# Router logits from extra value columns in a fused top-k attention and mixture-of-experts kernel

## The chip, the cores and the metric

The kernel runs on one core of a Trainium2 chip. The metric is the device time of one launch in microseconds (us). Five engines work side by side, each with its own queue of instructions in order: TensorE (PE; its weight loads are shown as PEld), VectorE (DVE), ScalarE (ACT), GpSimd (POOL) and SyncE (SP), which here issues DMAs. They are ordered against each other only by semaphores that the program counts by hand.

## What is computed

Attention over 2 x 8 heads of 576 tokens and width 64, in which each query keeps only its 32 largest scores, followed by a mixture of 8 experts with one expert per token and a capacity of 288.

```
scores = q @ k.T / 8;  mask = scores >= 32nd largest of the row
attn   = exp(scores - max) where mask, else 0;  attn /= sum(attn) + 1e-9
x      = attn @ v, the 8 heads of a token side by side    # 1152 x 512
logits = x @ w_gate                                        # 1152 x 8
expert = argmax(logits); gate = softmax(logits)[expert]
token i goes to the next free place of its expert, if that is < 288
out[i] = gate * (relu(x[i] @ w1[expert]) @ w2[expert]), else 0
```

All arrays are float32.

## The kernel before

**Pairs and tiles.** The 16 heads are taken as 8 pairs; pairs 0 to 3 are batch 0 and 4 to 7 batch 1. A pair has 9 tiles of up to 128 query rows (`TILES`): 4 full ones of each head, and one (number 4, `FULL`) that holds the 64 rows left of both. There are 72 tiles (`ALL`).

**The steps.** PE and ACT each run one loop over steps s = 0 to 97. In step s PE makes scores (`qk_heads`, in even steps of a pair two tiles at once; `qk_tail`), at s % 9 = 6 it also transposes q and k of the next pair (`load_and_transpose`, L563), then transposes the probabilities of tile s-25 (`transpose_probs`, L627), and then multiplies tile s-26 by the values (`weighted_values`, L656). ACT in step s does `excess` for tile s-22 (L948), copies one score tile to SBUF (L922), does the exponential of tile s-24 (L954) and copies the transposed probabilities of tile s-25 (`copy_pT`, L961). Both queues are strictly in this order. All transposes of the attention go into one PSUM tile, `ps_t`; whoever writes it waits for ACT's copy of what stood there. Scores alternate in `ps_s`; value sums collect in `ps_o`, one bank per head, 65 columns a tile: 64 values and a column of ones in `v_aug`, which gives the divisor.

**DVE** walks over groups of 3 tiles (m = 0 to 23): candidates by maxima of 8 (L1059), bounds, the search below them (L1105), the mark for POOL (L1124). At the end of a pair, and for the last two pairs at the end of each group, a check is made: `find_bad` writes a flag, SP moves it into one row (`gather_bad`, L325), and `count_bad` (L1139) reads it in the next group. `normalise(g, h)` divides the value sums of head h of pair g: `den` (L1187), `rden` (L1189), `x` (L1193). It is called at m = 3g+8 and 3g+9, for pair 5 at groups 22 and 23, for pairs 6 and 7 after the loop.

**POOL** does for each tile `push_down` (L471), released by DVE's mark, and `mask` (L476), which ACT's exponential waits for. The masks stand in its queue behind the push-downs of DVE's newest group.

**SP** issues every load in one fixed order. `load_qk(g)` waits for the transposes of pair g-1, `load_v(g)` until the value products of pair g-2 are done, `gather_bad(i)` for the flag.

**The router.** A chunk is 128 columns of x, one pair. `TURNED` gives the tile after whose value product a chunk is transposed (`transpose_x`, L671), tiles 18, 27, 36, 45, 52, 58 and 67; ACT copies it (`copy_xT`, L967) and one step later PE multiplies it by the gate weights (`logits`, L684) into free columns of `ps_o`, or of `ps_s` from chunk 4 on. DVE adds up the chunks (`add_logits`). The last chunk follows the last value product, between the placements of batch 0 (`place_first_batch`, L743). Then `choose_experts(1)` takes the maximum (L1212) and marks the experts, PE counts ranks (L694, L696), `assign_slots(1)` makes each token's place, `mark_slots(1)` (L1290) marks those of the first expert, and PE places batch 1's tokens for it (L743). After that PE runs the experts (L866, L884, L841) to the end.

Of the kernel before, what the change touches and what calls it, by code (L numbers as in the profile page):

```python
# [23 lines left out]
def routed_topk_attention_moe(nc, q, k, v, w_gate, w1, w2, out, capacity):  # L24
# [20 lines left out]
    TURNED = {TILES * 2: 0, TILES * 3: 1, TILES * 4: 2, TILES * 5: 3, TILES * 6 - 2: 4, TILES * 6 + FULL: 5, TILES * 7 + FULL: 6}  # L45
    SPARE = FULL * (D + 1) + P
# [16 lines left out]
    PITCH = DM + 4  # L63
# [12 lines left out]
    with ctx:  # L76
# [8 lines left out]
        k_nat = sb("k_nat", [P, TT, 2, D])  # L85
        v_aug = sb("v_aug", [P, 2, TT, 2, P])
# [26 lines left out]
        xT = sb("xT", [P, 2, TT * P])  # L113
# [8 lines left out]
        wg = sb("wg", [P, CH, E])  # L122
        w2_sb = sb("w2_sb", [P, 2, FH, DM])
        r_log = sb("r_log", [P, B, TT, E])
        r_max = sb("r_max", [P, TT])
# [32 lines left out]
        def carve(n):  # L158
# [18 lines left out]
        o_slots = [ps_o[:, h, 0:TT * (D + 1)].rearrange("p (t d) -> p t d", t=TT) for h in range(2)]  # L177

        XR = ps_s[:, 1].rearrange("p h s -> p (h s)")
        LOG = [ps_o[:, 0, SPARE + n % 2 * TT * E:SPARE + (n % 2 + 1) * TT * E].rearrange("p (t e) -> p t e", t=TT)  # L180
               for n in range(CH)]
        LOG += [ps_s[:, 0, 0, n * TT * E:(n + 1) * TT * E].rearrange("p (t e) -> p t e", t=TT) for n in range(CH)]
# [8 lines left out]
        qk_loaded = sem("qk_loaded")  # L191
        v_loaded = [sem("v_loaded0"), sem("v_loaded1")]
# [23 lines left out]
        xr_in_psum = sem("xr_in_psum")  # L216
        xr_copied = sem("xr_copied")
        logits_done = sem("logits_done")
        log_read = sem("log_read")
# [83 lines left out]
        def _(sp):  # L303
# [26 lines left out]
            load_v(1)  # L330
            load_qk(1)
            sp.dma_start(wg[:, :, :], w_gate.rearrange("(c p) e -> p c e", p=P)).then_inc(wg_loaded, 16)
# [19 lines left out]
            load_qk(6)  # L352
            fill(8, 12)
            gather_bad(3)
            load_v(3)
            load_qk(7)
            fill(12, 16)
            gather_bad(4)
            load_v(4)
# [9 lines left out]
            for i in range(8, CHECKS - 1):  # L369
                gather_bad(i)  # L370
            load_v(7)
            gather_bad(CHECKS - 1)
# [185 lines left out]
        def _(pe):  # L558
# [9 lines left out]
            def load_and_transpose(g, transposed):  # L568
# [47 lines left out]
            def transpose_probs(n, naturals):  # L616
                pe.wait_ge(exp_ready, n + 1)
                turned = sum(1 for at_tile, c in TURNED.items() if at_tile <= n - 2 and c < CH)
                if turned > 0:
                    pe.wait_ge(xr_copied, turned)  # L620
# [10 lines left out]
            def weighted_values(n):  # L631
                g, t = divmod(n, TILES)
                pe.wait_ge(pT_copied, n + 1)
                if t == 0:

                    pe.wait_ge(v_loaded[g % 2], VLOADS * (g // 2 + 1))
                    if g > 0:
                        pe.wait_ge(x_ready, 2 * g - 1)
# [3 lines left out]
                for h in heads_of(t):  # L642
                    for c in range(TT):
# [3 lines left out]
                        if t != FULL:  # L647
                            r = t if t < FULL else t - FULL - 1
                            width = D + 1 if h == 1 and r == FULL - 1 else P
                            dst = ps_o[:, h, r * (D + 1):r * (D + 1) + width]  # L650
                            lhs = src[0:keys, c * P:(c + 1) * P]
                        else:
                            width = P
                            dst = ps_o[0:TAIL, h, FULL * (D + 1):FULL * (D + 1) + P]
# [4 lines left out]
            def transpose_x(n, transposed):  # L659

                b, c = divmod(n, CH)
                pe.wait_ge(x_ready, 2 * (n + 1))
                if n < CH:
                    pe.wait_ge(pT_copied, transposed)
                else:
# [249 lines left out]
        def _(act):  # L915
# [58 lines left out]
            for s in range(ALL + LEAD + 4):  # L974
# [12 lines left out]
                if turned >= CH:  # L987
                    copy_xT(turned)
# [410 lines left out]
```

## Time and profile before

| | |
|---|---|
| Median of 3 runs | 468.6 us (467.25 to 469.59) |
| Profiled execution | 468.17 us |
| its span | 466.4 us |
| mean granted clock of TensorE | 0.988 |
| PE busy | 424.5 us (91%), 2753 instructions |
| DVE busy | 285.9 us (61%), 1393 |
| ACT busy | 241.8 us (52%), 428 |
| POOL busy | 239.7 us (51%), 229 |

The page of the profile shows the span in 40 slices of 11.7 us. The digits are tenths of busy time:

```profile
PE   2986768989899899899899999999999999999993
DVE  2599799999999999999899853501011122021210
ACT  2233358888878878798688894032312121222320
POOL 4054459889888798898899675031001010120310
```

The attention fills the first 25 slices, to about 292 us, the router part of one, and the experts the rest. Times below are from the start of the span. "Idle before <- releaser" says how long an engine stood before an instruction and what ended that.

### The profile page before, as it was taken

How to read it: one execution, taken by the hardware profiler on the slowest of the kernel's cores; microseconds unless marked ns; L12 is line 12 of the kernel's file. 1: busy time of each engine (PE TensorE's matmuls, PEld its weight loads, DVE VectorE, ACT ScalarE, POOL GpSimd, SP SyncE). 2: the span in 40 equal slices, each digit the busy share in tenths (PEclk: the TensorE clock that was granted, in tenths of full speed). 3: DMA queues.
4: the chain of work that ended last, by engine and by line, in shares of the span. 5: the costliest groups of instructions: out<-in, count | busy, mean ns of one | idle time of the engine just before them, and what ended most of it. 6: DMA issues, size and time to landing. Idle time of an engine off the chain costs nothing. (4 is left out here: it accounts for less than half of the span.)

```text
span 466.4 us, 8667 instructions
## 1 busy us (share of the span) xinstructions
PE 424.5 (91%) x2753; PEld 348.8 (75%) x2753; DVE 285.9 (61%) x1393; ACT 241.8 (52%) x428; POOL 239.7 (51%) x229
## 2 busy tenths in 40 slices
PE   2986768989899899899899999999999999999993
PEld 1653336767687777687788888786999999999771
DVE  2599799999999999999899853501011122021210
ACT  2233358888878878798688894032312121222320
POOL 4054459889888798898899675031001010120310
PEclk9999999999989999999899999999999999999998
DMA  4220205024041134021200105759999785867500
GB/s 101 53 48 5 51 1 142 3 47 107 21 138 28 28 116 116 1 70 49 94 1 2 27 3 201 262 183 366 324 319 335 275 288 193 273 222 236 191 22 19
DMA packets 53538, 57.85 MB, mean 124 GB/s; under 512 B 34286, under 2 KB 34286, under 8 KB 53488
## 3 DMA queue, kind: packets, MB, share of 16 engines
q1 hardware_dynamic: 51344, 52.51, 36.5%
q0 software_dynamic: 2144, 4.73, 2.8%
q8 instruction: 24, 0.39, 0.4%
q14 instruction: 26, 0.21, 0.2%
HBM read 45.39 MB, written 13.79 MB: 127 GB/s over the span
## 5 line engine op out<-in xcount | busy, mean ns | idle before, releaser
L471 POOL TENSOR_TENSOR rest<-below,scores 128x576 f32<-128x576 f32 x69 | 96.1, 1409 | 49.7 <-DVE below L1124 49.7
L656 PE MATMUL ps_o<-v_aug,pT 128*128 128x128 f32 (+5 forms) x800 | 118.2, 287 | 0.0
L656 PEld LDWEIGHTS ps_o<-v_aug,pT 128*128 128x128 f32 (+3 forms) x800 | 99.7, 183 | 13.4 <-issue 6.1
L476 POOL TENSOR_TENSOR probs<-scores,probs 128x576 f32<-128x576 f32 x72 | 101.0, 1418 | 2.8 <-ACT probs L948 2.8
L1059 DVE MAX8 cand<-scores 128x8 f32<-128x96 f32 x432 | 72.5, 243 | 13.8 <-ACT scores L922 13.8
L1025 ACT ACTIVATE scores<-ps_s 128x288 f32<-128x288 f32 x64 | 26.3, 411 | 104.0 <-PE ps_s L866 104.0
L922 ACT ACTIVATE scores<-ps_s 128x576 f32<-128x576 f32 x72 | 46.2, 648 | 44.2 <-PE ps_s L600 26.7
L866 PE MATMUL ps_s<-scores 128*128 128x192 f32 (+3 forms) x448 | 66.5, 306 | 0.0
L866 PEld LDWEIGHTS ps_s<-scores 128*128 128x128 f32 x448 | 64.4, 191 | 1.0 <-issue 0.7
L627 PE MATMUL ps_t<-ident,probs 128*128 128x128 f32 (+1 forms) x360 | 56.4, 289 | 8.8 <-issue 2.4
L539 POOL DMA_INDIRECT out_dram<-yo,numbers x15 | 13.7, 916 | 96.0 <-DVE yo L1358 94.5
L954 ACT ACTIVATE probs<-probs,nmax 128x576 f32<-128x576 f32 x72 | 55.4, 770 | 5.6 <-POOL probs L476 5.6
L948 ACT ACTIVATE probs<-scores,edge 128x576 f32<-128x576 f32 x72 | 55.6, 773 | 0.4
L627 PEld LDWEIGHTS ps_t<-ident,probs 128*128 128x128 f32 (+1 forms) x360 | 37.3, 138 | 23.9 <-issue 18.5
L600 PE MATMUL ps_s<-kT,qT 64*128 64x288 f32 x224 | 45.7, 507 | 9.9 <-ACT scores L922 9.9
L961 ACT ACTIVATE pT<-ps_t 128x640 f32<-128x640 f32 x72 | 50.3, 698 | 8.7 <-PE ps_t L627 8.7
L1124 DVE TENSOR_SCALAR_CACHE_REDUCE below<-scores,tops 128x576 f32<-128x576 f32 x72 | 54.3, 803 | 0.0
L1353 DVE COPY scores<-ps_s 128x288 f32<-128x288 f32 x20 | 9.2, 458 | 68.4 <-PE ps_s L884 68.4
L884 PE MATMUL ps_s<-scores,w_sb 128*128 128x192 f32 (+2 forms) x320 | 50.6, 319 | 0.0
L1105 DVE MAX8 next<-rest 128x8 f32<-128x576 f32 x72 | 49.5, 743 | 0.0
L884 PEld LDWEIGHTS ps_s<-scores,w_sb 128*128 128x128 f32 x320 | 49.4, 190 | 0.1
L600 PEld LDWEIGHTS ps_s<-kT,qT 64*128 64x128 f32 x224 | 26.9, 226 | 20.6 <-ACT scores L922 13.2
(129 smaller groups left out, 397.7 us busy)
## 6 DMA issues: line engine op xcount, KB each, us to landing
w_sb<-in_moe_w_dram SPq DMA_DIRECT2D x9, 2048.0 KB, 13.2
scores<-in_moe_w_dram SPq DMA_DIRECT2D x7, 2048.0 KB, 10.3
dispatched<-empty SPq DMA_DIRECT2D x18, 257.0 KB, 4.1
scores<-dispatched SPq DMA_DIRECT2D x21, 192.8 KB, 3.5
out_dram<-empty SPq DMA_DIRECT2D x9, 256.0 KB, 2.8
q_nat<-in_q_dram SPq DMA_DIRECT2D x16, 128.0 KB, 2.3
k_nat<-in_k_dram SPq DMA_DIRECT2D x16, 128.0 KB, 2.4
v_aug<-in_v_dram SPq DMA_DIRECT2D x16, 128.0 KB, 2.4
```

The source lines that it names most:

```text
L471: nc.gpsimd.tensor_tensor(rest[:, n % 3, :], below[:, n % 3, :], score_tile(n), ALU.mult).then_inc(rest_ready, 1)
L476: nc.gpsimd.tensor_tensor(probs[:, n % PROBS, :], score_tile(n), probs[:, n % PROBS, :], ALU.subtract).then_inc(masked_ready, 1)
L600: last = nc.tensor.matmul(ps_s[:, h, half, 0:HALF], qT[h * D:(h + 1) * D, g % 2, r * P:(r + 1) * P], kT[h * D:(h + 1) * D, g % 2, keys], s ...
L627: last = nc.tensor.transpose(ps_t[0:keys, c * P:(c + 1) * P], src[:, c * P:c * P + keys], ident[:, :])
L656: last = nc.tensor.matmul(dst, lhs, v_aug[0:keys, g % 2, c, h, 0:width], start=(c == 0), stop=(c == TT - 1))
L866: last = nc.tensor.matmul(dst, weights[:, c, f * P:(f + 1) * P], xdT[:, c, 0:width], start=(c == 0), stop=(c == CH - 1))
L884: last = nc.tensor.matmul(dst, w2_sb[:, parity, f, d * P:(d + 1) * P], hT[:, f, 0:width], start=(f == 0), stop=(f == FH - 1))
L948: nc.scalar.activation(probs[:, n % PROBS, :], score_tile(n), ACT.Relu, bias=edge[:, g % 2, t:t + 1], scale=-BIG).then_inc(excess_ready, 1)
L954: nc.scalar.activation(probs[:, n % PROBS, :], probs[:, n % PROBS, :], ACT.Exp, bias=nmax[:, g % 2, t:t + 1]).then_inc(exp_ready, 1)
L961: nc.scalar.activation(pT[:, n % 2, :], ps_t[:, 0:TT * P], ACT.Copy).then_inc(pT_copied, 1)
L1059: last = add(nc.vector.max(cand[:, j, c * 8:c * 8 + 8], part))
L1124: nc.vector.tensor_scalar(below[:, j, :], score_tile(n), tops[:, g % 2, t, FIRST - 1:FIRST], 0.0, ALU.is_lt, ALU.add, accum_out=count[:, g ...
```

## The change

The logits of a token are a sum over heads of (probabilities times values) times gate weights. The changed kernel multiplies values by gate weights first. For each pair PE transposes the pair's values (loaded a second time, into `v_nat`) into `ps_t`, ACT copies them (`copy_vT`), PE multiplies them by the pair's gate weights, laid out so that each head has 8 columns of its own (`vote_values`, also into `ps_t`), and ACT copies the result into columns 64 to 71 of `v_aug` (`copy_votes`). The value products then give 73 columns a tile: values, votes, divisor. `normalise` scales values and votes together and adds the votes to `r_log`. For the last head of each batch only the votes are scaled first, and the values later (`scale_last_head`): for batch 0 at once, for batch 1 after `choose_experts(1)`. `transpose_x`, `copy_xT`, `logits` and `add_logits` are gone.

The new steps stand at s = 20 for pair 0 and at s = 9g+22 for pair g: PE transposes the values at the end of step s and makes the votes at the end of step s+1; ACT copies the values at the start of step s+1 and the votes at the start of step s+2. The next `transpose_probs` waits for each copy. On SP there are a load of the values for every pair, which waits for the transposes of the pair before, a second DMA for the gate weights, and another order: the loads of v stand earlier against the gathers.

```diff
-    TURNED = {TILES * 2: 0, TILES * 3: 1, TILES * 4: 2, TILES * 5: 3, TILES * 6 - 2: 4, TILES * 6 + FULL: 5, TILES * 7 + FULL: 6}
+    TURNED = {2 * TILES + 2: 0}
+    TURNED.update({TILES * (g - 1) + LEAD + TILES: g for g in range(1, PAIRS)})
+    WIDE = D + E
...
+            def load_v_nat(g):
+                if g > 0:
+                    sp.wait_ge(vT_in_psum, g)
+                load_heads(g, v_h, v_nat, v_nat_loaded)
...
             load_qk(4)
+            load_v_nat(1)
             fill(0, 4)
             gather_bad(1)
             load_qk(5)
+            load_v(2)
+            load_v_nat(2)
             fill(4, 8)
             gather_bad(2)
-            load_v(2)
...
-            load_v(5)
             fill(20, 22)
             gather_bad(6)
-            fill(22, 24)
+            load_v(6)
+            load_v_nat(6)
             gather_bad(7)
-            load_v(6)
-            fill(24, 27)
...
-            def transpose_probs(n, naturals):
+            def transpose_probs(n, naturals, step):
                 pe.wait_ge(exp_ready, n + 1)
...
+                turned = sum(1 for at_step in TURNED if at_step < step)
+                voted = sum(1 for at_step in TURNED if at_step < step - 1)
+                pe.wait_ge(vT_copied, turned)
+                pe.wait_ge(votes_ready, voted)
...
+            def transpose_values(g, transposed, naturals):
+
+                pe.wait_ge(v_nat_loaded, VLOADS * (g + 1))
+                pe.wait_ge(nat_copied, 2 * naturals)
+                if transposed > 0:
                     pe.wait_ge(pT_copied, transposed)
                 for t in range(TT):
                     rows = P if t < FULL else TAIL
+                    last = nc.tensor.transpose(ps_t[:, t * P:t * P + rows],
+                                               v_nat[0:rows, t, :, :].rearrange("p h d -> p (h d)"), ident[0:rows, 0:rows])
+                last.then_inc(vT_in_psum, 1)
+
+            def vote_values(g, transposed):
+
+                pe.wait_ge(vT_copied, g + 1)
+                if g == 0:
+                    pe.wait_ge(wg_loaded, 32)
+                if transposed > 0:
+                    pe.wait_ge(pT_copied, transposed)
                 for t in range(TT):
                     rows = P if t < FULL else TAIL
+                    last = nc.tensor.matmul(ps_t[0:rows, t * 2 * E:(t + 1) * 2 * E], vT[:, t * P:t * P + rows],
+                                            wg[:, g % PAIRS_PER_B].rearrange("p h e -> p (h e)"), start=True, stop=True)
+                last.then_inc(votes_in_psum, 1)
...
+                if s - 1 in TURNED:
+                    vote_values(TURNED[s - 1], max(0, s - LEAD - 2))
+                if s in TURNED:
+                    transpose_values(TURNED[s], max(0, s - LEAD - 2), naturals)
...
+            carry_ranks()
             pe.wait_ge(hot_placed, TT)
-            place_first_batch(0, 4)
-            transpose_x(2 * CH - 1, ALL)
-            place_first_batch(4, 7)
-            logits(2 * CH - 1)
-            carry_ranks()
-            place_first_batch(7, 13)
+            place_first_batch(0, 10)
             router_ranks(1)
-            place_first_batch(13, CH * TT)
+            place_first_batch(10, CH * TT)
...
+            def copy_vT(g):
+                act.wait_ge(vT_in_psum, g + 1)
+                if g > 0:
+                    act.wait_ge(votes_in_psum, g)
+                nc.scalar.activation(vT[:, :], ps_t[:, 0:TT * P], ACT.Copy).then_inc(vT_copied, 1)
+
+            def copy_votes(g):
+                act.wait_ge(votes_in_psum, g + 1)
+                nc.scalar.activation(v_aug[:, g % 2, :, :, D:WIDE],
+                                     ps_t[:, 0:TT * 2 * E].rearrange("p (t h e) -> p t h e", t=TT, h=2),
+                                     ACT.Copy).then_inc(votes_ready, 1)
...
+                if s - 2 in TURNED:
+                    copy_votes(TURNED[s - 2])
+                if s - 1 in TURNED:
+                    copy_vT(TURNED[s - 1])
                 if 0 <= p < ALL:
                     excess(p)
...
+                scale_head(h, col, WIDE)
+                dve.wait_ge(x_ready, n + 1)
+                add_votes(b, n, x[:, :, col + D:col + WIDE])
...
             normalise(PAIRS - 1, 1)
             choose_experts(1)
+            scale_last_head(1)
             assign_slots(1)
```

## Rows read from the trace of the kernel before

**Rows 1.** By stretch: PE, PEld, DVE, ACT, POOL busy (count), PEclk, DMA, GB/s
```profile
131.00:229.00 98.00, 92.92 (x690) 74.46 (x688) 94.69 (x492) 79.53 (x131) 83.58 (x73) 1.00 0.22 63
...
256.00:292.24 36.24, 36.11 (x276) 30.83 (x274) 22.36 (x61) 26.79 (x47) 23.20 (x23) 1.00 0.26 83
292.24:301.45 9.21, 8.35 (x67) 7.05 (x67) 4.95 (x28) 0.94 (x2) 0.00 (x0) 1.00 0.89 296
```

**Rows 2.** The chain that ended last at the router: start us, us, what
```profile
292.24 1.09 PE ps_t L743 x8
...
295.02 1.16 PE ps_s L684 x10
...
296.44 0.21 DVE r_max L1212
...
301.45 0.60 PE ps_t L743 x3
```

**Rows 3.** Timeline, start us, us, engine: value products and the division that reads them
```profile
192.38 1.37 PE L656 MATMUL ps_o<-v_aug,pT 128*128 128x65 f32 x10
...
196.70 0.14 DVE L1187 TENSOR_SCALAR den<-ps_o 128x5 f32<-128x5 f32 x1
...
219.47 1.37 PE L656 MATMUL ps_o<-v_aug,pT 128*128 128x65 f32 x10
```

**Rows 4.** The timeline of PE: the transposition that opens the full stretch
```profile
255.65 0.74 PE L627 MATMUL ps_t<-ident,probs 128*128 128x128 f32 x5 [0.69 <-ACT pT L961]
```

**Rows 5.** Costliest groups by line: busy us, mean ns of one | idle before
```profile
L1193 DVE TENSOR_TENSOR x<-ps_o,rden 128x320 f32<-128x320 f32 x16 | 7.8, 489 | 0.4
```

**Rows 6.** The timeline of PE: five transpositions of probabilities around the first chunk
```profile
134.07 0.76 PE L627 MATMUL ps_t<-ident,probs 128*128 128x128 f32 x5
...
138.03 0.76 PE L627 MATMUL ps_t<-ident,probs 128*128 128x128 f32 x5
...
141.23 0.77 PE L627 MATMUL ps_t<-ident,probs 128*128 128x128 f32 x5
...
144.21 0.77 PE L627 MATMUL ps_t<-ident,probs 128*128 128x128 f32 x5
...
146.37 0.74 PE L627 MATMUL ps_t<-ident,probs 128*128 128x128 f32 x5
```

**Rows 7.** The timeline of PE: a chunk whose copy no score matmul hides
```profile
224.01 0.83 PE L671 MATMUL ps_t<-ident,x 128*128 128x128 f32 x5
225.68 0.73 PE L627 MATMUL ps_t<-ident,probs 128*128 128x128 f32 x5 [0.84 <-issue]
```

**Rows 8.** The timeline of ACT: first and last operation of one step
```profile
121.08 0.77 ACT L948 ACTIVATE probs<-scores,edge 128x576 f32<-128x576 f32 x1
...
122.94 0.70 ACT L961 ACTIVATE pT<-ps_t 128x640 f32<-128x640 f32 x1
```

**Rows 9.** The timeline of PE: k's transposes and the transposition after them
```profile
125.88 0.86 PE L563 MATMUL ps_t<-ident,k_nat 128*128 128x128 f32 x5 [0.74 <-ACT qT L927]
127.52 1.30 PE L627 MATMUL ps_t<-ident,probs 128*128 128x128 f32 x5 [0.79 <-issue]
```

**Rows 10.** The timeline of PE before the first probabilities
```profile
60.81 2.29 PE L600 MATMUL ps_s<-kT,qT 64*128 64x288 f32 x8 [1.27 <-ACT scores L922]
...
67.27 1.41 PE L563 MATMUL ps_t<-ident,q_nat 128*128 128x128 f32 x5
```

**Rows 11.** The timeline of SP's queue and DVE around gather 7
```profile
225.62 0.52 SPq L325 DMA_DIRECT2D bad_row<-bad  x1
226.18 0.59 SPq L307 DMA_DIRECT2D v_aug<-in_v_dram  x1
...
229.16 0.28 DVE L1139 TENSOR_REDUCE worst<-bad_row 1x1 int32<-1x128 f32 x1 [1.64 <-DMA bad_row<-bad]
```

**Rows 12.** Busy time by stretch, columns as in rows 1: the two stretches with less clock
```profile
126.00:131.00 5.00, 4.21 (x20) 3.60 (x20) 4.93 (x33) 3.45 (x6) 4.97 (x4) 0.66 0.38 85
...
229.00:234.00 5.00, 4.27 (x21) 3.81 (x22) 4.69 (x32) 3.95 (x6) 5.00 (x5) 0.66 0.54 187
```

More of the change, by code:

```diff
@@ L176, in routed_topk_attention_moe @@
         ps_o = ctx.enter_context(nc.psum_tensor("ps_o", [P, 2, 512], F32))
[L177 to L182, printed above, removed]
+        o_slots = [ps_o[:, h, 0:TT * (WIDE + 1)].rearrange("p (t d) -> p t d", t=TT) for h in range(2)]
         RANK = ps_s[:, 0, 1, 0:(TT + 1) * E].rearrange("p (t e) -> p t e", t=TT + 1)
@@ L330, in _ @@
             load_v(1)
+            load_v_nat(0)
             load_qk(1)
-            sp.dma_start(wg[:, :, :], w_gate.rearrange("(c p) e -> p c e", p=P)).then_inc(wg_loaded, 16)
+            sp.wait_ge(wg_clean, 1)
+            for h in range(2):
+                sp.dma_start(wg[h * D:(h + 1) * D, :, h, :],
+                             w_gate.rearrange("(c h d) e -> h d c e", h=2, d=D)[h]).then_inc(wg_loaded, 16)
             load_qk(2)
@@ L348, in _ @@
             load_qk(5)
+            load_v(2)
+            load_v_nat(2)
             fill(4, 8)
             gather_bad(2)
-            load_v(2)
             load_qk(6)
+            load_v(3)
+            load_v_nat(3)
             fill(8, 12)
             gather_bad(3)
-            load_v(3)
             load_qk(7)
+            load_v(4)
+            load_v_nat(4)
             fill(12, 16)
             gather_bad(4)
-            load_v(4)
+            load_v(5)
+            load_v_nat(5)
             fill(16, 20)
             gather_bad(5)
-            load_v(5)
             fill(20, 22)
             gather_bad(6)
-            fill(22, 24)
+            load_v(6)
+            load_v_nat(6)
             gather_bad(7)
-            load_v(6)
-            fill(24, 27)
-            for i in range(8, CHECKS - 1):
-                gather_bad(i)
+            fill(22, 27)
+            gather_bad(8)
+            gather_bad(9)
             load_v(7)
-            gather_bad(CHECKS - 1)
+            load_v_nat(7)
+            gather_bad(10)
+            gather_bad(11)
             def load_w1(k, e):
@@ L566, in transpose_nat, with load_and_transpose @@
                 last.then_inc(qkT_in_psum, 1)
-            def load_and_transpose(g, transposed):
+            def load_and_transpose(g, transposed, step):
+                turned = sum(1 for at_step in TURNED if at_step < step - 1)
+                if turned > 0:
+                    pe.wait_ge(votes_ready, turned)
                 pe.wait_ge(qk_loaded, LOADS * (g + 1))
@@ L648, in weighted_values @@
                             r = t if t < FULL else t - FULL - 1
-                            width = D + 1 if h == 1 and r == FULL - 1 else P
-                            dst = ps_o[:, h, r * (D + 1):r * (D + 1) + width]
+                            width = WIDE + 1 if h == 1 and r == FULL - 1 else P
+                            dst = ps_o[:, h, r * (WIDE + 1):r * (WIDE + 1) + width]
                             lhs = src[0:keys, c * P:(c + 1) * P]
@@ L653, in weighted_values @@
                             width = P
[L654 removed]
+                            dst = ps_o[0:TAIL, h, FULL * (WIDE + 1):FULL * (WIDE + 1) + P]
                             lhs = src[0:keys, c * P + h * TAIL:c * P + (h + 1) * TAIL]
@@ L1168, in recheck @@
                 dve.sem_inc(thr_checked, 1)
[L1170 to L1178 removed]
             def normalise(g, h):
[L1182 removed]
+                b, pair = divmod(g, PAIRS_PER_B)
+                col = b * PITCH + pair * 2 * D + h * D
+                ends = pair == PAIRS_PER_B - 1 and h == 1
                 dve.wait_ge(pv_done, TILES * g + (FULL + 1 if h == 0 else TILES))
```

109 lines of the change are left out of this document (38 added, 71 removed).

## The prediction

> **What bounds the kernel now.** I read the table by stretch first. From 131 to 229 us TensorE (PE) is busy 92.9 of 98.0 us and VectorE (DVE) 94.7 of 98.0; from 256 to 292 PE alone is full (36.1 of 36.2 us) and DVE is at 22.4; between 292.24 and 301.45 neither is full [rows 1]. So the attention has two engines with almost no room, its drain has one, and the router between attention and experts is a chain of small steps. The chain of work that ended last shows that router: after the last value product at 292.24 us PE transposes the last chunk, multiplies it by the gate weights, and only at 296.44 us does DVE take the first maximum over logits; the second batch's tokens are placed for the first expert from 301.45 [rows 2]. From there to the end the experts run on PE and the change doesn't touch them.
>
> Then I asked who follows whom in the attention. DVE's last division of pair 3 starts at 196.70 us; the value products that it reads ended at 192.38 + 1.37 = 193.75 [rows 3]. So DVE has only some 3.0 us of slack against PE there: if PE falls further behind than that, DVE stands still in `normalise`, and all that DVE releases stands with it. In the other direction, PE's transposition at 255.65 us, where the pure PE stretch begins, came after 0.69 us of waiting for a copy of ScalarE (ACT) [rows 4]; by the code that copy's tile has gone through POOL's mask, which stands in POOL's queue behind `push_down` of DVE's newest group. What holds DVE up therefore arrives at 255.65 almost undiminished.
>
> **The router's end.** Removed from the path: four steps of PE and ACT between 292.24 and DVE's maximum at 296.44, 4.20 us [rows 2]. In their place DVE does two small operations for the divisor, one product of 40 columns and one sum of 40 columns, each priced as the maximum over the same 40 columns, 0.21 with 0.02 between: 0.95 us with the start. Gain 3.25. The last head's full scaling now stands between `choose_experts` and `assign_slots`, 0.49 us [rows 5] and 0.02. Net gain 2.75 us. PE's side of it, twenty placements of 0.27 us (eight instructions are four of them, 1.09) [rows 2], takes 5.4 us and still fits beneath the 6.5 that are left.
>
> **The drain after 255.65.** Two chunk transpositions (0.8 each [rows 7]) with their logits (1.16 each [rows 2]) leave it: 4.0 us. Pair 7's value transposition, its votes and their waits come in, 3.3 us (worked out below). Net gain 0.7 us.
>
> **PE in the attention.** The arithmetic per pair is the same: five transposes and five small matmuls. What differs is where they stand.
> - The old chunk: the interval between two probability transpositions that holds the chunk's transposes is 3.96 us against 2.98 without, the one that holds the logits 3.20 against 2.16: 2.0 us a chunk [rows 6]. ACT's copy was hidden by score matmuls, and the logits had a place of their own in PSUM.
> - The new one: everything goes through `ps_t`. The values are transposed at the end of a step 9g+22, and the next step has no score matmuls. Where that happened before, the next transposition came 1.67 us after the start of the transposes [rows 7], not 0.8. The votes then wait for `copy_pT` of the tile just transposed. ACT, which begins the step with the values' copy, needs from its first operation to the end of `copy_pT` 122.94 + 0.70 - 121.08 = 2.56 us [rows 8]; PE is through with its 2.16 us sooner, so it stands about 0.4. Then the votes, 1.2. The votes' copy (80 elements a partition; I take 0.25 us) is covered by the score matmuls of step 9g+24. Sum 1.67 + 0.4 + 1.2 = 3.3 us, and I take 3.45 with the handshakes. The ends for this: 2.0 (all hidden as before) and 4.2 (both waits a whole copy).
> - The two waits of the next pair's q and k transposes, 0.74 and 0.79 us [rows 9], stay.
> - Pair 0's votes come at step 20, before 61 us, where PE's matmuls still take about twice as long (five transposes 1.41 us). PE had 1.27 us idle there [rows 10]. Transposes 1.41, wait 0.74, votes 2.4 make 4.55, less the idle time 3.3 us, and all later steps of PE and ACT move by it, since they are one loop. Bounds: nothing, if the loop had other slack, and 4.6.
>
> By the value products that end pair 3 PE has done four new groups (pairs 1 to 4) and has been rid of two old ones: 3.3 + 4 x 3.45 - 2 x 2.0 = 13.1, less 0.3 of waiting that it no longer does: 12.8 us later than before.
>
> **DVE.** Each `normalise` gets eight more columns (40 more of 360 elements, about 0.04 us of its 0.49) and one sum that waits for it (0.21, and some 0.05 of lost overlap): 0.3 us, sixteen times, less the chunk sums taken out (0.2 or less each). Alone this would be some 3.3 us to the end of the attention; but while DVE waits for PE it is hidden. At pair 3's last division DVE is 12.8 - 3.0 = 9.8 us late, and 0.8 later come to it before check 7.
>
> **SP.** `load_v(6)` and the new `load_v_nat(6)` now stand ahead of `gather_bad(7)`. In the profile gather 7 went out at 225.62 and DVE, which needs it, got on at 229.16 after 1.64 us of waiting [rows 11]. `load_v(6)` waits for pair 4's value products, which ended at 219.47 + 1.37 = 220.8 [rows 3] and come 12.8 + 3.45 - 2.0 = 14.2 later, at 235.0; eight issues of 0.59 [rows 11] make 239.7, while the check's result is there at 225.6 + 10.6 = 236.2. DVE waits some 3 us more: 13.6 us late, 14.2 with the two divisions that follow. Bounds 0 and 4. The earlier gathers keep about a microsecond of margin each.
>
> **The sum.** PE could make good a part of its delay after step 72, where no scores are left; DVE's can't be made good. So 255.65 moves by 14.2. Then -0.7 and -2.75: +10.8 us. The profiled execution took 468.17 us (a span of 466.4 and 1.8 around it), 0.4 below the median of 468.6. 468.2 + 10.8 = 479.0 us.
>
> **A rule about the clock.** From 126 to 131 us the granted clock is 0.66 on average, so part of it is at the lower of the two levels (1.2 GHz), and the same from 229 to 234 [rows 12]; each costs 5 x 0.34 = 1.7 us. The first begins right after the two q/k waits, and the transposition in it takes 1.30 us where others take 0.77 [rows 6, 9]. The Trainium skill ("TensorE: Matmul & The Clock Gate", "A second HAM failure mode: psum-queue depth-cycling") says that an engine which idles briefly between groups of matmuls, as a PSUM buffer is handed round, can swing between the two clocks. That speaks against this change, which adds two such waits right ahead of those of q and k. By that rule the clock would fall in each of the four pairs that load q and k after 77 us, and the time would be that of rival 1 or more; the trace agrees once, while two such steps between 131 and 229 us kept 1.00 [rows 1].
>
> **Rivals.**
> 1. More low-clock stretches: three more of 1.7 us, each felt by DVE: 484 us. For: the new waits stand next to those ahead of the stretch at 126. Against: the two q/k steps that kept the full clock. 0.15.
> 2. The waits are mostly covered: each new group costs about the old 2.0 us and pair 0's is felt. PE is then 7 us late, DVE 4.3 at pair 3, the gather adds 2: 470 to 472 us. For: PE is not busy in 5.1 of the 98 us [rows 1]. 0.14.
> 3. The other side: pair 0's votes fall wholly in PE's idle time and the groups cost what the old ones did. Then PE's delay stays under DVE's 3.0 us of slack, which is the point that decides; DVE keeps its own pace, and only its sums count. The drain gains 2 and the router 2.75; DVE loses 1.5 (if the sums overlap) to 3.3: 465.0 to 466.7 us. Against it: the step after 9g+22 has nothing in front of the transposition. Faster 0.09, within the noise 0.09 (with cases between 2 and 3).
> 4. That the logits don't come out of the attention's own sums, so that the waits at 292 to 296 remain: nothing in the code leaves one there; 0.02, with 482 us.
>
> **How the numbers follow.** The main case, 475 to 483 us, has 0.51. Slower by over 0.5% (about what a measurement of this kernel can tell from no change) are the main case and rivals 1, 2 and 4: 0.82. The range reaches from the lower edge of rival 2 to rival 1 with one stretch more and the upper bounds of the groups: 469.5 to 487.
>
> **What would show it.** Right: PE idle before the probability transposition after each value transposition, about 0.85 us; PE idle before the votes, 0.4; DVE waiting for `ps_o` in `normalise` of pairs 0 to 3, 1.5 to 3 us each; DVE waiting longer for gather 7; the 255.65 step near 270; from the last value product to DVE's maximum about 1 us, to the second placement 6.5. Wrong: DVE without waits for `ps_o`, or the first probability transposition where it was. The prediction fails most easily at pair 0's 3.3 us and at the 3.0 us of slack, since both enter whole.

## The result and the profile after

The changed kernel took 482.0 us in the median of 4 runs (477.7 to 488.1), the kernel before 469.1 beside it (467.3 to 470.9, 4 runs): a ratio of 1.0245 with a 95% interval of 1.016 to 1.033, slower by 11.5 us. Ratios, here and below, leave out executions over 1.5% above the fastest of their kernel (here the 488.1), medians and ranges don't, so the two can differ by some us. The forecast was 479.0 and slower.

The profiled execution took 481.6 us with a span of 479.9; the span before was 466.4. The attributions in this section are differences of these two. First what the engines did, then the same stretch of the attention as in [rows 1] (columns as there) and three short ones that belong to [rows 12]:

```profile
PE 427.4 (89%) x2753; PEld 350.0 (73%) x2753; DVE 294.7 (61%) x1406; ACT 244.0 (51%) x436; POOL 239.9 (50%) x229
...
126.00:131.00 5.00, 3.70 (x31) 3.11 (x28) 4.90 (x27) 3.17 (x5) 5.00 (x5) 1.00 0.00 0
131.00:229.00 98.00, 88.32 (x625) 69.95 (x624) 90.92 (x464) 76.44 (x126) 76.45 (x66) 0.97 0.26 69
169.00:173.00 4.00, 4.00 (x20) 3.55 (x21) 3.80 (x22) 2.92 (x5) 4.00 (x4) 0.57 0.53 119
...
255.00:262.00 7.00, 5.79 (x33) 5.02 (x32) 6.79 (x33) 5.25 (x10) 5.56 (x5) 0.76 0.00 0
```

Between 131 and 229 us PE lost 4.6 us of busy time against [rows 1] and DVE 3.8. Both wait more. The attention has three stretches with less clock now, where the kernel before has the two of [rows 12]: from 134 to 140 us (0.72), from 169 to 173 (0.57) and within 255 to 262 (0.76); each costs about 1.7 us.

The timeline of PE has, in every pair from 1 on, the group that the forecast described: transposes of the values, 0.84 us of idle time, the probabilities, value products, 0.46 us of waiting, the votes.

```profile
159.00 0.83 PE L690 MATMUL ps_t<-ident,v_nat 128*128 128x128 f32 x5
160.68 0.74 PE L649 MATMUL ps_t<-ident,probs 128*128 128x128 f32 x5 [0.84 <-issue]
161.25 1.47 PE L679 MATMUL ps_o<-v_aug,pT 128*128 128x128 f32 x10
163.19 1.25 PE L703 MATMUL ps_t<-wg,vT 128*128 128x16 f32 x10 [0.46 <-ACT pT L976]
164.37 1.24 PE L621 MATMUL ps_s<-kT,qT 64*128 64x288 f32 x8
```

The two waits are 1.30 us. The whole group, read between two transpositions on either side of it: 12.10 us (190.33 to 202.43, with q's and k's transposes) where the kernel before has 8.51 (181.29 to 189.80), so 3.59 us. The list of PE's waits gathers them (us in total, times, longest); the first had 2.4 before, the second didn't exist:

```profile
PE ps_t L649 <- issue: 6.8, 9, 0.8
PE ps_t L703 <- ACT pT L976: 3.0, 6, 0.7
```

On DVE the second division of pairs 0, 1 and 2 waits for the value products, and the checks' gathers are waited for in more places than the one in [rows 11] (these are numbers 4 and 7):

```profile
107.59 0.16 DVE L1198 TENSOR_SCALAR den<-ps_o 128x5 f32<-128x5 f32 x1 [0.94 <-PE ps_o L679]
...
141.01 0.17 DVE L1198 TENSOR_SCALAR den<-ps_o 128x5 f32<-128x5 f32 x1 [1.13 <-PE ps_o L679]
...
174.49 0.16 DVE L1198 TENSOR_SCALAR den<-ps_o 128x5 f32<-128x5 f32 x1 [1.69 <-PE ps_o L679]
...
186.67 0.27 DVE L1158 TENSOR_REDUCE worst<-bad_row 1x1 int32<-1x128 f32 x1 [1.99 <-DMA bad_row<-bad]
...
241.84 0.27 DVE L1158 TENSOR_REDUCE worst<-bad_row 1x1 int32<-1x128 f32 x1 [2.20 <-DMA bad_row<-bad]
```

At the other end, the transposition of [rows 4] and the router of [rows 2]:

```profile
271.14 0.74 PE L649 MATMUL ps_t<-ident,probs 128*128 128x128 f32 x5 [0.70 <-ACT pT L976]
...
307.45 0.16 DVE L1198 TENSOR_SCALAR den<-ps_o 128x5 f32<-128x5 f32 x1 [4.54 <-PE ps_o L679]
308.11 0.20 DVE L1224 TENSOR_TENSOR r_log<-r_log,r_part 128x40 f32<-128x40 f32 x1
308.34 0.20 DVE L1243 TENSOR_REDUCE r_max<-r_log 128x5 f32<-128x40 f32 x1
...
314.12 1.05 PE L762 MATMUL ps_t<-scores,x 128*128 128x128 f32 x7 [0.43 <-DVE scores L1321]
```

So the 13.5 us by which the span grew are +15.5 up to the transposition of 271.14 (255.65 before), -0.3 in the drain from there to the last value product's end at 307.41 (36.3 us; before 292.24 - 255.65 = 36.6), -2.5 from there to the second batch's placements (6.7 us against 9.2), and +0.8 in the experts.

The surprise is in the costliest groups by line. The sums of eight columns, priced at 0.21 us, took 0.74 us each:

```profile
L1224 DVE TENSOR_TENSOR r_log<-r_log,x 128x40 f32<-128x40 f32 x12 | 8.9, 739 | 0.4
L1213 DVE TENSOR_TENSOR x<-ps_o,rden 128x360 f32<-128x360 f32 x14 | 7.5, 533 | 0.5
L1222 DVE COPY r_log<-x 128x40 f32<-128x40 f32 x2 | 0.4, 195 | 0.1
```

### The profile page after: what moved, and what is told of

It is laid out like the page before. It is cut to its first block and busy times, and to the rows that moved or that the text cites. A ratio compares the mean times of both kernels' runs of the same rounds, so it can differ in the third digit from the quotient of the medians.

```text
span 479.9 us, 8768 instructions
## 1 busy us (share of the span) xinstructions
PE 427.4 (89%) x2753; PEld 350.0 (73%) x2753; DVE 294.7 (61%) x1406; ACT 244.0 (51%) x436; POOL 239.9 (50%) x229
## 5 line engine op out<-in xcount | busy, mean ns | idle before, releaser
L679 PEld LDWEIGHTS ps_o<-v_aug,pT 128*128 128x128 f32 (+3 forms) x800 | 100.7, 184 | 13.6 <-issue 6.4
L494 POOL TENSOR_TENSOR probs<-scores,probs 128x576 f32<-128x576 f32 x72 | 101.0, 1415 | 12.2 <-ACT probs L963 12.1
L557 POOL DMA_INDIRECT out_dram<-yo,numbers x15 | 13.8, 918 | 96.2 <-DVE yo L1389 94.7
L621 PE MATMUL ps_s<-kT,qT 64*128 64x288 f32 x224 | 44.1, 498 | 8.7 <-ACT scores L937 8.7
L621 PEld LDWEIGHTS ps_s<-kT,qT 64*128 64x128 f32 x224 | 25.5, 220 | 18.5 <-ACT scores L937 10.7
```

The source lines that it names most:

```text
L494: nc.gpsimd.tensor_tensor(probs[:, n % PROBS, :], score_tile(n), probs[:, n % PROBS, :], ALU.subtract).then_inc(masked_ready, 1)
L621: last = nc.tensor.matmul(ps_s[:, h, half, 0:HALF], qT[h * D:(h + 1) * D, g % 2, r * P:(r + 1) * P], kT[h * D:(h + 1) * D, g % 2, keys], s ...
L679: last = nc.tensor.matmul(dst, lhs, v_aug[0:keys, g % 2, c, h, 0:width], start=(c == 0), stop=(c == TT - 1))
```

## The experiments

Three theories were to be told apart. **H**: PE's hand-overs through `ps_t` set the delay, and DVE waits for PE. **D**: DVE's own new work sets it. **Q**: the gathers, behind SP's value loads, set it. After the fifth run D got a mechanism, **P**: a DVE operation with both inputs in SBUF stands still until POOL's operation in hand ends.

**1. The votes apart.**

```
+        VOTES = ps_o[:, 1, SPARE:SPARE + TT * 2 * E]     # free columns of ps_o's second bank
 vote_values:      - pe.wait_ge(pT_copied, transposed)     matmuls and ACT's copy use VOTES, not ps_t
 transpose_probs, load_and_transpose:      - pe.wait_ge(votes_ready, ...)
```

> The changed kernel with the votes written into free columns of the second bank of ps_o, so that they don't wait for the copy of the probabilities before them and the next transposition doesn't wait for the votes' copy; everything else as changed. If the hand-overs in ps_t are the cost: PE's 0.46 us before the votes of pairs 1 to 5 and the 0.48 after those of pairs 6 and 7 are gone, the value products that end pair 3 come 4 x 0.46 = 1.8 us earlier than the changed kernel's 206.4, and the time falls by 1.5 to 2.5 us to about 479.5. If DVE's own added sums are the cost, PE's earlier work changes nothing: 481.5. If SP's order is the cost: the loads of v go out 1.8 us earlier, so also about 1.8 less; the second run of this set tells these two apart.

475.9 us (475.2 to 480.0, 4 runs) beside 469.0; ratio 1.0185 (1.013 to 1.024). Of DVE's three waits for value products in the divisions one was left, 0.51 us. The medians say 6.1 us less than the changed kernel, the ratios 2.8; the intervals overlap, so the size is loose. H and Q had both forecast a gain of about 2 us and D none, so it speaks against D, and that loosely.

**2. Gathers first.** Each `gather_bad` moves ahead of the value loads that stood before it in SP's queue.

> The changed kernel with each gather of a check issued ahead of the loads of v, as in the kernel before, instead of behind them; nothing else. DVE waited in the changed kernel for gathers 3, 4, 5 and 7 for 0.57, 1.99, 0.70 and 2.20 us, in the kernel before only for gather 7, 1.64. If SP's order is the cost, all of the 3.8 us more is gained: about 478. If PE's lateness is the cost, DVE only waits at the divisions of pairs 2 and 3 for what it no longer waits at the gathers, and only what follows pair 3 is gained: 0.6 to 2 us, about 480.5. If DVE's sums are: 3.8, as with SP.

479.1 us (475.9 to 483.6, 5 runs); ratio 1.0214 (1.018 to 1.025), not told apart from the changed kernel, and it doesn't tell the forecast of Q (478) from that of H (480.5). From check 2 on the gathers' waits are gone but for 0.73 and 0.53 us. DVE waits for the value products instead. The profiled execution was the longest of the five, with a span of 481.8:

```profile
110.19 0.16 DVE L1198 TENSOR_SCALAR den<-ps_o 128x5 f32<-128x5 f32 x1 [2.08 <-PE ps_o L679]
...
146.37 0.16 DVE L1198 TENSOR_SCALAR den<-ps_o 128x5 f32<-128x5 f32 x1 [3.94 <-PE ps_o L679]
...
180.95 0.16 DVE L1198 TENSOR_SCALAR den<-ps_o 128x5 f32<-128x5 f32 x1 [3.72 <-PE ps_o L679]
```

That the edit moved the waiting there is not shown, for PE was late in this execution by things that the edit doesn't touch. Pair 0's votes took 2.22 us (1.28 in the changed kernel), so that the first transposition of probabilities started at 75.00 us instead of 72.80, and from 134 to 152 us the granted clock was 0.53. By the code the `v` loads, behind which the gathers stood, wait for PE, so the gathers' waits can be PE's delay under another name; whether they are is left to runs 3 and 7.

**3. The late division.** DVE's second `normalise` of pairs 0 to 4 goes behind the bounds and the search of its group.

> The changed kernel with the second head's division of pairs 0 to 4 moved behind the bounds and the search of the same group, some 5 us later in DVE's queue; no work is added or left out. If DVE is held by PE at these divisions, the waits of 0.94, 1.13 and 1.69 us for ps_o vanish, DVE gets that much ahead until a gather behind the loads of v (which wait for PE) holds it again: the time falls by 1 to 3 us, about 480, and the waits for gathers grow. If DVE's own sums are the cost, the 3.8 us of waits for ps_o are DVE idle time regained: 478. If SP's order alone is, nothing: 481.5.

481.9 us (477.0 to 485.3, 4 runs); ratio 1.0201 (1.016 to 1.025). No wait for value products is left in the moved divisions, but DVE waits 1.99, 2.56 and 4.67 us for gathers 3, 4 and 7 (0.57, 1.99 and 2.20 in the changed kernel), and once PE waits 3.5 us for a division. The profiled execution was the longest here too, but its first transposition of probabilities (72.92 us) and its first stretches with less clock (around 136 and 171 us) are those of the changed kernel. Check 7 comes at 243.66 us, in the changed kernel at 241.84. So the waiting moved from the value products to the gathers, and up to there nothing was gained by choosing where DVE waits. The times can't tell the two kernels apart.

**4. The sums doubled.**

```
+  nc.vector.tensor_tensor(r_again[:, :, :], votes, votes, ALU.add).then_inc(again, 1)
+  dve.wait_ge(again, n + 1)      # in add_votes, ahead of the sum
```

> The changed kernel with one more DVE operation of 40 columns, with its wait, beside each sum of votes: about 0.23 us for each of 16 heads, 2.8 us to the end of pair 5, 3.7 in all. The result is the same. If DVE's own sums bind, the time rises by 2.8 to 3.5 us: 485. If PE binds up to pair 3, the operations of its 8 heads fall into DVE's waits and only the later ones are felt: 0.5 to 1.5 us more, 482.5.

485.4 us (483.6 to 489.0, 4 runs); ratio 1.0384 (1.033 to 1.044): 3.3 us over the changed kernel by the medians, 6.5 by the ratios. I first read that as sums that show whole. The groups by line say otherwise: the added operations took 9.9 us, and the old ones, now directly behind them, 1.14 us each instead of 0.74:

```profile
L1228 DVE TENSOR_TENSOR r_log<-r_log,x 128x40 f32<-128x40 f32 x12 | 13.7, 1141 | 0.4
L1223 DVE TENSOR_TENSOR r_again<-x 128x40 f32<-128x40 f32 x14 | 9.0, 646 | 0.5
```

Some 15 us were added to DVE, of which a quarter to a half shows.

**5. The sums in the kernel before.**

```
 normalise, behind the division:
+  dve.wait_ge(x_ready, n + 1)
+  dve.wait_ge(again, n)
+  nc.vector.tensor_tensor(r_again[:, :, :], x[:, :, col:col + E], x[:, :, col + E:col + 2 * E], ALU.add).then_inc(again, 1)
```

> The DVE part of the change alone, in the kernel before: every head's division is followed by one more addition of eight columns per query tile (40 elements wide, waiting for the division as the changed kernel's own sums do); the result is not used, and nothing is added to PE, ACT or the DMA queues. Theory H (PE's hand-overs set the pace up to pair 3 and DVE has 3.0 us of slack there): 468.7 to 470.5, at most 1.5 us over the kernel before (469.0). Theory D (DVE's own chain binds as much as PE's, as the doubled sums suggested): 16 additions of 0.23 us show nearly whole, 472 to 473. Both theories forecast that the chain router end stays 4.2 us.

474.9 us (473.2 to 475.5, 4 runs) beside 467.7; ratio 1.0134 (1.009 to 1.018): +6.3 us, more than either theory gave, with nothing added to PE. The 16 additions took 8.6 us (199 to 1134 ns each).

**6. The same operation with an input in PSUM.**

```
 normalise, ahead of the division:
+  dve.wait_ge(again, n)
+  nc.vector.tensor_tensor(r_again[:, :, :], o_slots[h][:, :, 0:E], <rden over E columns>, ALU.mult).then_inc(again, 1)
```

> The kernel before with one more DVE operation per head, as in the run with sums in before (474.9 us, 16 additions of 537 ns in the mean, 199 to 1134), with the same 40 columns, but one of its two inputs in PSUM (the value products) and the other in SBUF (the divisor), just ahead of the division; its result is not used. Theory P (a DVE operation with both inputs in SBUF stands still until GpSimd's operation in hand has ended; one with an input in PSUM does not): every one takes 0.20 us, and with some 0.03 around it that is 12 x 0.23 = 2.8 us in the attention's part that DVE paces, 3.7 at most: 470.3 to 471.7. Rival: any small operation more costs DVE half a microsecond there: 474 to 475.5, with durations as before of 0.2 to 1.1 us.

468.9 us (468.3 to 473.4, 11 runs) beside 468.1; ratio 1.0011 (0.999 to 1.004): no measurable difference, and less than the 470.3 to 471.7 that P had forecast. The rival that any small operation more costs half a microsecond (474 to 475.5) falls. All sixteen took 189 to 201 ns. The timelines of both, from the divisor to the next work of the group (run 5 first, then this one):

```profile
107.20 0.49 DVE L1195 TENSOR_TENSOR x<-ps_o,rden 128x320 f32<-128x320 f32 x1
107.72 0.46 DVE L1200 TENSOR_TENSOR r_again<-x 128x40 f32<-128x40 f32 x1
108.10 0.42 DVE L1081 MAX8 tops<-cand 128x8 f32<-128x48 f32 x3
```

```profile
106.63 0.20 DVE L1196 TENSOR_TENSOR r_again<-ps_o,rden 128x40 f32<-128x40 f32 x1
106.75 0.48 DVE L1198 TENSOR_TENSOR x<-ps_o,rden 128x320 f32<-128x320 f32 x1
107.15 0.42 DVE L1081 MAX8 tops<-cand 128x8 f32<-128x48 f32 x3
```

Operations of DVE overlap by about 0.08 us unless one waits for the other. From the start of the divisor to `tops` a head takes 1.30 us in run 5 (106.80 to 108.10), 0.92 here (106.23 to 107.15) and 0.80 in the kernel before. So a sum that waits and has both inputs in SBUF costs 0.5 us; the same columns out of PSUM cost 0.12. The two runs differ in place and in the wait for the division as well as in the memory; of the 0.38 us between them 0.26 are the longer operation (0.46 against 0.20), the rest is the overlap lost to waiting.

**7. The values' copy covered**, on top of run 1.

```
-    TURNED.update({TILES * (g - 1) + LEAD + TILES: g for g in range(1, PAIRS)})
+    TURNED.update({TILES * g + LEAD - 1: g for g in range(1, PAIRS)})     # next step has score matmuls
+    # pairs 6 and 7: transposed into ps_s[:, 1], no probabilities wait for that copy
```

> The kernel with the votes apart (475.9) with one more edit: the values' transposes of pairs 1 to 5 go at the end of a step that is followed by score matmuls, so that ACT's copy of them runs behind those; those of pairs 6 and 7, for which no scores are left, go into the scores' second slot in PSUM, which is free by then, so that the probabilities' transposition does not wait for their copy at all. Theory H: PE loses the 0.84 us before the transposition seven times, 5.9 us, of which 4.2 lie ahead of pair 5; the time falls to 470 to 473. Theory D (DVE's own work sets the pace): PE's gain turns into waiting, 475 to 477. Theory Q (SP's order and the gathers set it): also 475 to 477, with the waits for the gathers longer instead.

471.7 us (470.5 to 472.5, 10 runs); ratio 1.0062 (1.004 to 1.009). PE's timeline has the same work as above without its two waits:

```profile
152.11 0.86 PE L694 MATMUL ps_t<-ident,v_nat 128*128 128x128 f32 x5
152.70 1.29 PE L623 MATMUL ps_s<-kT,qT 64*128 64x288 f32 x8
153.92 0.76 PE L649 MATMUL ps_t<-ident,probs 128*128 128x128 f32 x5
154.52 1.47 PE L680 MATMUL ps_o<-v_aug,pT 128*128 128x128 f32 x10
155.92 1.28 PE L707 MATMUL ps_o<-wg,vT 128*128 128x16 f32 x10
157.14 0.77 PE L649 MATMUL ps_t<-ident,probs 128*128 128x128 f32 x5
```

Runs 1 and 7 together take the ratio from 1.0245 to 1.0062: 8.6 us by the ratios, 10.3 by the medians. Removed were the two rows of PE's waits shown above, 9.8 us. H holds in the main. Q falls: SP's order is still that of the changed kernel, and Q had forecast 475 to 477. Not all of the gain need be PE's, though: twelve sums of DVE took 8.9 us in the changed kernel's profile and 4.9 in this one (739 and 409 ns each), with POOL's operations at other moments beside them. What was left, DVE's checks 2 to 5 at 117.6, 149.0, 179.9 and 211.7 us, is the pace of run 5 (117.5, 148.6, 179.4, 211.7), in which PE has none of the new work.

**8. Nine sums on GpSimd.** They follow POOL's own work for the group, and DVE's next division waits for them, since it overwrites their columns.

> The changed kernel with nine of the sixteen additions of votes (heads 0 to 6, 8 and 9) taken from DVE and given to GpSimd, which does them behind its own work for the same group; nothing changes on PE, ACT or SP. Theory H: DVE waits for PE anyway, so it only waits longer: 481 to 482.5 against 482.0. Theory D: nine times 0.3 us are gone from the binding chain, 478.8 to 479.8. If GpSimd's small additions hold back its push-downs, it comes out at 482.5 to 485 and the rows of DVE waiting for rest grow.

494.7 us (491.4 to 500.3, 4 runs); ratio 1.056 (1.046 to 1.066), slower than all the rest. The sum itself takes 0.2 us on POOL, but DVE waits for it 22 us in all:

```profile
111.05 0.21 POOL L500 COPY r_log<-x 128x40 f32<-128x40 f32 x1
```

```profile
111.37 0.53 DVE L1233 TENSOR_TENSOR x<-ps_o,rden 128x360 f32<-128x360 f32 x1 [4.62 <-POOL r_log L500]
```

I had allowed for delayed push-downs and overlooked this: head 1's division comes before POOL has finished the group in which head 0's was made. It says nothing for or against D. **Runs 1, 7 and 8 together** gave 493.5 us (ratio 1.052, 1.047 to 1.057); the edit on GpSimd is the same, and its waits hide what the other two return.

> Votes apart, the values' copy covered and nine of the sums on GpSimd, together. If PE and DVE bind in turn (H and D both hold in part), neither alone returns the loss but both together do: 466 to 470, near the kernel before (469.0), since its router end is 2.7 us shorter and its drain as long. If PE alone binds: 470 to 473, as with the copy covered. If DVE alone binds: 472 to 476. PE still has 2.1 to 2.6 us more work per pair (values' transposes and votes) than the kernel before in all pairs but those that had a chunk.

**9. The parts kept**: the changed kernel without an addition of two SBUF inputs in the main part.

```
 normalise:
+  nc.vector.tensor_tensor(r_parts[:, :, :, r], o_slots[h][:, :, D:WIDE], <rden over E>, ALU.mult).then_inc(log_ready, 1)
-  scale_head(h, col, WIDE), then add_votes(b, n, ...)
+  scale_head(h, col, D)
 once a batch:
+  nc.vector.reduce_sum(r_log[:, b], r_parts[...], AX.X)     # batch 1: its first seven heads, the last one added
```

> The changed kernel (482.0) with another form of the sums: each head's eight columns are divided by one operation of their own out of PSUM (0.20 us) into a place of their own, and one reduction per batch adds them up; no addition with both inputs in SBUF is left in the main part. PE, ACT, SP and GpSimd are as in the changed kernel. Theory P says that this takes 0.64 + 0.04 - 0.20 = 0.48 us from DVE per head. If DVE alone set the pace: 475 to 476. If PE's hand-overs alone did: 481 to 482.5. Both in part, as the earlier runs say: 477.5 to 480, with DVE's waits for the value products in the divisions longer than the 0.9, 1.1 and 1.7 us of the changed kernel.

478.8 us (477.3 to 480.1, 4 runs); ratio 1.020 (1.015 to 1.025): 3.2 us less by the medians and 2.2 by the ratios, with intervals that overlap, where DVE's busy time fell by 6.8 (294.7 to 287.9). DVE waits longer for the value products at the same three places, where it waited 0.94, 1.13 and 1.69 us:

```profile
108.99 0.16 DVE L1198 TENSOR_SCALAR den<-ps_o 128x5 f32<-128x5 f32 x1 [1.66 <-PE ps_o L679]
...
142.41 0.16 DVE L1198 TENSOR_SCALAR den<-ps_o 128x5 f32<-128x5 f32 x1 [1.95 <-PE ps_o L679]
...
175.89 0.16 DVE L1198 TENSOR_SCALAR den<-ps_o 128x5 f32<-128x5 f32 x1 [2.61 <-PE ps_o L679]
```

Part of that is this execution's own: pair 0's votes took 2.22 us, and PE's first transposition of probabilities started at 74.69 us against 72.80 in the changed kernel.

**10. All of it:** votes apart, copy covered, parts kept; and **11.** the same with the gathers first.

> Votes apart, the values' copy covered (471.7 together) and the sums in the form that doesn't meet GpSimd. There DVE ran at the pace of the kernel before with sums (its checks at 117.6, 149.0, 179.9 and 211.7 us against 117.5, 148.6, 179.4 and 211.7), so DVE sets that pace, and 0.48 us less per head shows: theory P with DVE as the bound, 12 x 0.48 = 5.8 us less, 466 to 467.5, under the kernel before. If PE takes over (it has 2 us of work more per pair without a chunk): 468 to 470. If P is wrong: 471 to 472.5.

> The same with SP's order of the run gathers first: each gather issued ahead of the value loads. In the kernel with the copy covered DVE waited 0.3 to 0.9 us for seven of its gathers, 4.3 us in all. If DVE is held by those as well: 1 to 3 us under the kernel without this edit, 464 to 466.5. If the waits move to the value products, as they did in gathers first: within 1 us of it.

468.5 us (466.2 to 472.2, 12 runs), ratio 1.0001 (0.997 to 1.003), and 468.3 us (466.6 to 469.7, 12 runs), ratio 0.9996 (0.997 to 1.002). Neither can be told from the kernel before; SP's order is worth nothing measurable here. The first lies where the forecast had put it if PE takes over (468 to 470), not at the 466 to 467.5 of DVE as the only bound. In the stretch of [rows 1] it has both engines as full as before:

```profile
131.00:229.00 98.00, 93.02 (x674) 75.33 (x675) 94.76 (x489) 80.95 (x136) 81.13 (x72) 0.97 0.26 72
```

Its last value product ends 2.4 us later than before (294.67, where the divisor starts, against 292.27), and the router gives that back: the second batch's placements start at 301.04, before at 301.45. No version tried is shown to beat the kernel before.

## Why the prediction was right, and where not

- **Router's end.** Forecast 4.20 replaced by 0.95, net -2.75. Measured: the maximum starts 0.93 us after the last value product, the placements 6.7 after it; -2.5. The missing 0.2 is a wait of 0.51 us ahead of `r_rank`, where 0.15 stood before.
- **Drain.** Forecast -0.7, measured -0.3.
- **A pair's group.** Forecast 1.67 + 0.4 + 1.2, taken as 3.45; measured 3.59, with the idle times of 0.84 and 0.46 in all five pairs loaded in the loop. Pairs 6 and 7 have one wait of 0.48 more behind the votes, since no scores cover their copy; this was not foreseen.
- **Pair 0: wrong.** Forecast +3.3, measured +0.57 (72.80 against 72.23 for the first probability transposition). The step that failed is the votes' 2.4 us at half rate. The timeline shows them and the scores behind them at full rate, and only the next scores slow again:

```profile
61.22 1.28 PE L703 MATMUL ps_t<-wg,vT 128*128 128x16 f32 x10 [0.79 <-ACT vT L982]
62.43 1.24 PE L621 MATMUL ps_s<-kT,qT 64*128 64x288 f32 x8
65.61 2.29 PE L621 MATMUL ps_s<-kT,qT 64*128 64x288 f32 x8 [1.94 <-ACT scores L937]
```

In the profiles of runs 2, 7, 9 and 10 the votes took 2.22 us, and in run 2 that transposition started at 75.00, 2.8 us later than in the kernel before. The granted clock from 60 to 62 us was 1.00 in the changed kernel's profile and 0.50 in run 7's. So the forecast took one of two cases that both occur, and the profiled execution was the other.
- **PE at pair 3's end.** Forecast +12.8, measured +12.6 (205.00 + 1.38 against 193.75), in part by luck: 0.57 + 4 x 3.59 - 2 x 2.0 = 10.9, and the rest is one more stretch at low clock (169 to 173: 4 x 0.43 = 1.7 us, while that of 126 came back around 136). That is a third of rival 1. Of the swings that the rule on the clock spoke of there was one more than before and not three: the clock fell right behind the waits that ended at 135.53, 168.95 and 258.23 us, and stayed full behind those that ended at 103.60 and 202.43.
- **DVE: the mechanism half right, a size wrong.** DVE did wait for PE, by 0.9 to 1.7 us in three pairs (forecast: 1.5 to 3 in four). The fourth was the one on which the sum rests: at pair 3's last division DVE didn't wait. It came at 207.51 us, 1.1 after PE's products had ended at 206.38, and so was 10.8 us late by what it had lost earlier (waits in the pairs before, 1.99 us at gather 4, and its own sums), where 9.8 was forecast by PE alone. A sum was priced at 0.21 us, with its other costs 0.3 us a head, and as hidden. It took 0.74 us on average and was not all hidden. I took the 0.21 us from a maximum over 40 columns, an operation with one tensor input. Run 5 against run 6 shows that forty columns more cost +6.3 us or nothing measurable, by their form. In the changed kernel run 9 returned 2.2 to 3.2 us of the 6.8 that it took off DVE. At bottom the error is in how [rows 1] and [rows 3] were read: a distance of 3.0 us from PE was called slack of DVE. But DVE set the pace there, 94.7 of 98 us busy with PE 3 us ahead of it; that distance is PE's room, and DVE had none, as run 5 shows. The other side, rival 3, took DVE's sums as 1.5 to 3.3 us; in run 5 they alone exceed its whole gain at the router.
- **SP and gather 7: wrong in size.** The issue time was right (forecast 239.7, measured 239.65), but DVE waited 2.20 us where 1.64 stood before, not 3 more (239.7 - 236.2 made it 3.5). DVE came to it 12.1 us late instead of 10.6, and went on 2.2 us after the gather's issue where it had been 3.5 before. Run 3, in which this wait grew while others vanished, and runs 10 and 11, which differ in SP's order alone, show that it is hardly a cost of its own.
- **The total.** Forecast 14.2 - 0.7 - 2.75 = +10.8; measured 15.5 - 0.3 - 2.5 + 0.8 = 13.5. The first term is in part luck, since misses offset each other: pair 0 cost 2.7 us less than forecast, one low-clock stretch 1.7 more; at check 7 DVE was 12.7 us late where 13.6 was forecast, and from there to 271.14 it lost 2.8 more instead of 0.6, with sums of 1.37 and 1.07 us and a wait of 0.69 for a gather in between. The 0.8 lies in the experts, where the placed tokens' way through DRAM ended 0.6 us late for PE once; only this kernel's profile has it, and why was not followed.

The split of the loss by experiment: the two hand-overs of each group 8.6 to 10.3 us, the form of the sums 2.2 to 3.2 (run 9; the same step from run 7 to run 10 gives 3.2 by the medians and 2.9 by the ratios, with intervals that don't overlap). The two parts are not independent, since DVE's sums got shorter by 4.0 us when PE's waits went. With both gone nothing is left: the last value product still ends 2.4 us later than before, and the router returns that. PE's additional 2 us per pair without a chunk and DVE's small product per head would explain those 2.4 us; no run takes them apart. What was shown is the sum: with both edits the loss is gone. The split between the two, and between the two hand-overs, is loose.

## What to carry to other kernels

Work that is moved off a chain at the end into a full main part must be priced in the main part, with its waits. Here it stopped costing time only when it had places of its own for its results, a step whose other work covered its copies, and sums in a form that didn't meet GpSimd; even then it gained nothing. When two engines run a few microseconds apart and both are nearly full, the one behind has no slack; the distance is the room of the one ahead. Price a small DVE operation by a row with the same kinds of operands in the same memories and beside the same work of other engines, not by one with the same number of columns. A run whose profile is longer than its median may be late for reasons of its own: compare its clock and its first steps before reading its waits. And when a wait vanishes in one row look for it in the other rows before counting a gain.

## What the runs showed of the hardware

A DVE addition of 40 columns with both inputs in SBUF ends when POOL's operation in hand ends. In the changed kernel (POOL's row, then DVE's):

```profile
108.55 1.41 POOL L494 TENSOR_TENSOR probs<-scores,probs 128x576 f32<-128x576 f32 x1
```

```profile
108.58 1.43 DVE L1224 TENSOR_TENSOR r_log<-r_log,x 128x40 f32<-128x40 f32 x1
```

POOL's ended at 109.96 and DVE's at 110.01; 130.36 + 0.40 = 130.76 follows POOL's end at 130.70 in the same way, and 142.00 + 0.70 = 142.70 that at 142.64. With POOL idle, at 308.11, the same line took 0.20 us. A copy of the same columns (one input) took 0.20 us at 231.01, in the middle of POOL's operations from 230.33 to 233.10, and so did all products with an input in PSUM (run 6), beside the same work of POOL. The time shows as duration of the DVE operation and not as a wait before it, so no list of waits has it.

The kernel before had such a row already, in the first batch's choice of experts (POOL's row, then DVE's):

```profile
271.57 1.41 POOL L476 TENSOR_TENSOR probs<-scores,probs 128x576 f32<-128x576 f32 x1 [0.26 <-ACT probs L948]
```

```profile
271.70 1.33 DVE L1213 TENSOR_TENSOR r_dif<-r_log,r_max 128x40 f32<-128x40 f32 x1
```

POOL's ended at 272.98 and DVE's at 273.03; the same line took 0.20 us at 296.67, with POOL idle. It could have been read before the change was priced.

The Trainium skill ("SBUF — State Buffer", "Who interferes with whom") says that a DVE instruction with two SBUF inputs contends with a GpSimd instruction that reads SBUF, and that the port pair which the two share is an exclusive lock. The rows agree, up to 1.43 us for 0.20 us of work. A price from these rows would have been 0.2 us and on average half of a POOL operation of 1.41, an estimate of 0.9 us a sum where POOL is always busy; 0.74 was measured.

A second addition directly behind the first is held by POOL's next operation: in run 4 the pair took 0.65 and 1.14 us on average.
